# Expert tiles: the hidden activations turned by transposing DMAs as two 16-bit planes instead of by TensorE

**Profile.** The page is one execution under the profiler, slowest core; times in us unless marked ns, Lnnn a source line. Parts: engine busy times, 40 slices in busy tenths (PEclk is TensorE's granted clock), DMA queues, the critical chain, the costliest instruction groups (busy, mean ns, idle before and its releaser), DMA issues.

```text
span 999.2 us, 21674 instructions
## 1 busy us (share of the span) xinstructions
PE 990.3 (99%) x5854; PEld 854.5 (86%) x5855; DVE 403.2 (40%) x803; ACT 424.7 (43%) x727; POOL 204.7 (20%) x198
## 2 busy tenths in 40 slices
PE   9999999999999999999999999999999999999997
PEld 8889998998998998989888888888888888888886
DVE  3666632433433424446563222242366364222222
ACT  2247755555555555567522222232365453222221
POOL 4540000020110200200343222222222232222222
PEclk9999999999999999999999999999999999999999
DMA  9963440000000000053216222243266452212211
GB/s 304 298 221 127 153 174 1 1 32 1 1 32 0 0 31 0 32 191 127 86 52 221 67 63 63 68 159 118 88 242 249 136 178 61 74 55 63 63 44 35
DMA packets 48379, 97.66 MB, mean 98 GB/s; under 512 B 19389, under 2 KB 24893, under 8 KB 44224
## 3 DMA queue, kind: packets, MB, share of 16 engines
q1 hardware_dynamic: 25536, 68.59, 19.9%
q0 software_dynamic: 10992, 27.84, 8.9%
q10 hardware_dynamic: 11808, 0.68, 0.8%
HBM read 81.31 MB, written 20.37 MB: 102 GB/s over the span
## 4 chain that ended last, share of the span: by engine, by line
PE 97%; issue 1%; DVE 1%; ACTq 0%; ACT 0%; DMA 0%; DVEq 0%; POOL 0%; POOLq 0%
PE bank L822 28%; PE bank L824 28%; PE bank L823 28%; PE bank L968 3%; PE bank L719 2%; PE bank L914 2%; PE bank L730 2%; PE bank L745 1%; PE bank L872 1%; PE bank L782 1%; PE bank L700 1%; PE bank L879 0%; DMA square<-c_sq 0%; DVE sco L1356 0%; PE bank L685 0%
## 5 line engine op out<-in xcount | busy, mean ns | idle before, releaser
L822 PE MATMUL bank<-ew,xgT_hi 128*128 (+1 forms) x328 | 131.5, 401 | 0.0
L822 PE MATMUL bank<-xs_hi,mw 128*128 128x384 f32 x384 | 129.9, 338 | 0.0
L824 PE MATMUL bank<-xs_hi,mw 128*128 128x384 f32 x384 | 129.5, 337 | 0.0
L823 PE MATMUL bank<-xs_lo,mw 128*128 128x384 f32 x384 | 129.0, 336 | 0.0
L822 PE MATMUL bank<-ew,hT_hi 128*128 (+1 forms) x320 | 128.3, 401 | 0.2 <-DVE hT_lo L1638 0.2
L824 PE MATMUL bank<-ew,xgT_lo 128*128 (+1 forms) x328 | 128.1, 391 | 0.0
L823 PE MATMUL bank<-ew,xgT_hi 128*128 (+1 forms) x328 | 127.9, 390 | 0.0
L824 PE MATMUL bank<-ew,hT_lo 128*128 (+1 forms) x320 | 125.1, 391 | 0.0
L823 PE MATMUL bank<-ew,hT_hi 128*128 (+1 forms) x320 | 124.9, 390 | 0.0
L822 PE MATMUL bank<-mw,g_hi 128*128 128x512 f32 x288 | 114.6, 398 | 0.0
L824 PE MATMUL bank<-mw,g_lo 128*128 128x512 f32 x288 | 113.7, 395 | 0.0
(11 more groups left out here) (229 smaller groups left out, 1694.7 us busy)
## 6 DMA issues: line engine op xcount, KB each, us to landing
raw<-w_ex SPq DMA_DIRECT2D x32, 1024.0 KB, 4.8
stage<-w_ff SPq DMA_DIRECT2D x16, 512.0 KB, 3.3
out<-blank SPq DMA_DIRECT2D x3, 1536.0 KB, 11.2
x_rows<-x2sb SPq DMA_DIRECT2D x6, 768.0 KB, 3.6
kbuf<-kN SPq DMA_DIRECT2D x16, 256.0 KB, 5.2
vbuf<-vN SPq DMA_DIRECT2D x16, 256.0 KB, 6.0
qbuf<-qT SPq DMA_DIRECT2D x15, 256.0 KB, 5.6
kTd<-kT SPq DMA_DIRECT2D x9, 256.0 KB, 7.0
```

Source lines behind the costliest of these rows:

```text
L822: pe.matmul(o, a_hi, b_hi, start=first, stop=False)
L823: pe.matmul(o, a_hi, b_lo, start=False, stop=False)
L824: return pe.matmul(o, a_lo, b_hi, start=False, stop=last)
```

**Starting point.**

| what | before |
|---|---|
| time, median of three | 1000.28 us |
| span of the profiled execution | 999.2 us |
| TensorE matmuls busy | 990.3 us (99%) |
| VectorE busy | 403.2 us (40%) |
| ScalarE busy | 424.7 us (43%) |
| chain that ended last: share of TensorE | 97% |
| chain that ended last: line 968, the hidden transposes | 3% |
| 16 DMA engines busy, 791.41 to 803.67 us | 0.30 |
| granted TensorE clock, 640 to 920 us | 1.00 |
| ScalarE `hT_hi` from PSUM, 128x512 (line 1246), one | 596 ns |

**Computes.**

```python
def reference(**kwargs):
    ...
    attn_out = _attn_ref(**attn_kwargs)              # 4 x 8 heads x 576 x 64, decaying causal products
    B, H, S, D = attn_out.shape
    x = np.ascontiguousarray(attn_out.transpose(0, 2, 1, 3)).reshape(B * S, H * D)
    x = _moe_ref(x=x, **moe_kwargs)                  # softplus(x @ w_in) @ w_out, 512 -> 2048 -> 512
    return _moe2_ref(x=x, **moe2_kwargs)

def _moe2_ref(x, w_gate, w_noise, noise, w1, w2) -> np.ndarray:
    N, D = x.shape                                   # 2304 tokens, 512
    E = w_gate.shape[1]                              # 8 experts, hidden size 1024
    ...
    out = np.zeros((N, D), dtype=np.float32)
    for e in range(E):
        for k in range(2):
            mask = top2[:, k] == e
            if not mask.any():
                continue
            h = np.maximum(x[mask] @ w1[e], 0.0)
            out[mask] += top2_w[mask, k, None] * (h @ w2[e])
    return out.astype(np.float32)
```

**Patch.** In the tiles of the loop, from tile 2 up to the last but one, TensorE no longer turns the hidden values. ScalarE copies each PSUM half as 16-bit words into `flat`, the low words and the high words of the 512 values as two planes. The SyncE queue sends each half through a transposing DMA into `turned_h`. VectorE joins the two planes into fp32 words (`joined`, which lies in the same memory as `hT_lo`), ScalarE takes relu and the high part from there, VectorE relu and the low part. The first two tiles and the last keep TensorE's turns. The SyncE queue now issues the turns between the weight loads.

```diff
+        flat, _ = place("flat", [P, 2, 2, 512], U16, a)
         hid, a = place("hid", [P, F2], F32, a)
...
+        joined, _ = place("joined", [P, FT2, P], F32, a)
         hT_lo, a = place("hT_lo", [P, FT2, P], F32R, a)
...
+            def turn_hidden(g):
+                for h in range(2):
+                    if h == 0:
+                        alone(sp, flat_done, g - TURNED_FROM + 1)
+                    else:
+                        alone(sp, relu_done, g + 1)
+                    alone(sp, hid_joined, 2 * g + h - 1)
+                    sp.dma_start_transpose(turned_h[:, h, :, :], flat[:, h, :, :].rearrange("p t n -> p (t n)")
+                                           ).then_inc(ld_hid[h], 16)
+
+            load_weights(1, 0)
+            load_weights(0, 1)
+            sp.wait_ge(x2_stored, 16 * NCH)
+            turn_hidden(2)
...
+            with sp.Fori(1, prior) as i:
+                for g in (2 * i + 1, 2 * i + 2):
+                    turn_hidden(g + 1)
+                    load_weights(g + 1, 0)
+                    load_weights(g, 1)
...
             def step(i, s, this, after):
                 g = 2 * i + s
-                hidden_transpose(g)
                 expert_in(g + 1, 1 - s, *after)
                 tile_transpose(g + 2, s, i + 2)
                 expert_out(g, *this)
...
+            def flatten(g, h):
+                if h == 0:
+                    act.wait_ge(m1_half, g - TURNED_FROM + 1)
+                else:
+                    act.wait_ge(m1_done, g + 1)
...
+                nc.scalar.activation(flat[:, h, :, :], m1_ps[h].bitcast(U16).rearrange("p (n t) -> p t n", t=2),
+                                            ACT.Copy).then_inc(relu_done if h else flat_done, 1)
+
+            def split_joined(g):
+                for h in range(2):
+                    act.wait_ge(hid_joined, 2 * g + h + 1)
+                    nc.scalar.activation(hT_hi[:, 4 * h:4 * h + 4, :], joined[:, 4 * h:4 * h + 4, :], ACT.Relu
+                                         ).then_inc(hT_hi_done, 1)
...
-                split_hidden(g, g)
+                split_joined(g)
+                if not last:
+                    flatten(g + 1, 0)
                 split_weights(g + 1, 0)
                 split_tile(g + 2, s)
-                next_tile(i, s)
+                if last:
+                    relu(g + 1, TURNED_FROM)
+                else:
+                    flatten(g + 1, 1)
+                split_weights(g, 1)
+                next_rows(i, s)
...
+            def join_hidden(g):
+                for h in range(2):
+                    dve.wait_ge(ld_hid[h], (g - 1) * 16)
+                    if h == 0:
+                        dve.wait_ge(m2_done, g)
+                    out = joined[:, 4 * h:4 * h + 4, :].bitcast(U16).rearrange("p k (n t) -> p k n t", t=2)
+                    for t in range(2):
+                        last = dve.tensor_copy(out[:, :, :, t], turned_h[:, h, KT * t:KT * t + KT, :])
+                    last.then_inc(hid_joined, 1)
+                for h in range(2):
+                    k = slice(4 * h, 4 * h + 4)
+                    dve.wait_ge(hT_hi_done, 2 * g + h + 1)
+                    dve.scalar_tensor_tensor(hT_lo[:, k, :], joined[:, k, :], 0.0, as32(hT_hi[:, k, :]),
+                                             ALU.max, ALU.subtract).then_inc(hT_lo_done, 1)
+
             def step(i, s, end=False):
                 g = 2 * i + s
-                split_hidden(g)
+                join_hidden(g)
                 split_weights(g + 1, 0)
                 split_tile(g + 2, s)
                 split_weights(g, 1)
```

More of the change, by code:

```diff
@@ L23 @@
 U32 = mybir.dt.uint32
+U16 = mybir.dt.uint16
 ACT = mybir.ActivationFunctionType
@@ L177, in build @@
         assert a <= R_C
+        turned_h, _ = place("turned_h", [P, 2, 2 * KT, P], U16, a)
         hE_hi, a = place("hE_hi", [P, FT2, P], F32R, a)
@@ L237, in build @@
         assert a <= R_W
-        T_E, T_ROW, T_PAR, T_PAIR, T_TWO, T_PRIOR, T_PREV = range(7)
+        T_E, T_ROW, T_PAR, T_PAIR, T_TWO, T_PRIOR, T_PREV, T_BEFORE = range(8)
         T_FIRST, T_NEXT, T_SPLIT, T_LOAD = 0, 1, (2, 3), (4, 5)
@@ L251, in build @@
         LATE = 10
+        TURNED_FROM = 2
         bk = [bank(f"bank{i}") for i in range(4)]
@@ L320, in build @@
         m1_done, relu_done, hT_made = sem("m1_done"), sem("relu_done"), sem("hT_made")
+        m1_half, flat_done, hid_joined = sem("m1_half"), sem("flat_done"), sem("hid_joined")
+        ld_hid = [sem(f"ld_hid{h}") for h in range(2)]
         hT_hi_done, hT_lo_done, m2_done, y_done = (sem(n) for n in ("hT_hi_done", "hT_lo_done", "m2_done", "y_done"))
@@ L527, in _ @@
             pair = entry(sp, T_PAIR, 0, PAIR_LOW, PAIR_HIGH)
[L529 to L532, removed]
+            prior = entry(sp, T_PRIOR, 0, PAIR_LOW - 1, PAIR_HIGH - 1)
+            def turn_hidden(g):
[11 more added lines that the diff above has]
+            turn_hidden(2)
+            load_weights(2, 0)
+            load_weights(1, 1)
+            turn_hidden(3)
+            load_weights(3, 0)
+            load_weights(2, 1)
+            with sp.Fori(1, prior) as i:
[3 more added lines that the diff above has]
+                    load_weights(g, 1)
+            load_weights(2 * pair, 0)
+            load_weights(2 * pair - 1, 1)
             alone(sp, sent_y[0], pair * 16 + 16)
@@ L960, in expert_in @@
                 at_least(pe, relu_done, g)
-                expert_in_part(s, par, 0, range(KT))
+                expert_in_part(s, par, 0, range(KT)).then_inc(m1_half, 1)
                 expert_in_part(s, par, 1, range(KT)).then_inc(m1_done, 1)
@@ L1039, in _ @@
             pe.wait_ge(relu_done, 2)
-            expert_in_part(0, 0, 0, range(KT))
+            expert_in_part(0, 0, 0, range(KT)).then_inc(m1_half, 1)
             pe.wait_ge(tab_done, 1)
@@ L1065, in _ @@
             third = slot_of(2 * prior + 2)
-            hidden_transpose(2 * prior + 1)
             expert_in(2 * prior + 2, 0, *third)
@@ L1232, in _, with relu, split_hidden @@
             keep_x2(NCH - 1)
-            def relu(g):
+            def relu(g, free):
                 act.wait_ge(m1_done, g + 1)
-                at_least(act, hT_made, g)
+                act.wait_ge(hT_made, free)
                 nc.scalar.activation(hid[:, 0:512], m1_ps[0], ACT.Relu)
                 nc.scalar.activation(hid[:, 512:1024], m1_ps[1], ACT.Relu).then_inc(relu_done, 1)
-            def split_hidden(g, done=0, h_hi=hT_hi):
-                act.wait_ge(hT_made, g + 1)
+            def flatten(g, h):
[3 more added lines that the diff above has]
+                    act.wait_ge(m1_done, g + 1)
+                if isinstance(g, int) and g == TURNED_FROM:
+                    act.wait_ge(hT_made, TURNED_FROM)
+                nc.scalar.activation(flat[:, h, :, :], m1_ps[h].bitcast(U16).rearrange("p (n t) -> p t n", t=2),
[5 more added lines that the diff above has]
+                                         ).then_inc(hT_hi_done, 1)
+            def split_hidden(made, done=0, h_hi=hT_hi):
+                act.wait_ge(hT_made, made)
                 if done is not None:
@@ L1260, in split_weights, with next_rows, step @@
                                              raw[:, w], ACT.Copy).then_inc(w_hi_done[p], 1)
[L1262 to L1265, removed]
+            def next_rows(i, s):
                 alone(act, sent_y[1 - s], (i + s) * 16)
-                load_meta(act, meta_y, 1 - s, g + 1, ld_my[1 - s])
-            def step(i, s):
+                load_meta(act, meta_y, 1 - s, 2 * i + s + 1, ld_my[1 - s])
+            def step(i, s, last=False):
                 g = 2 * i + s
@@ L1315, in _ @@
             split_second(1, 0)
-            split_hidden(0, 0)
+            split_hidden(1, 0)
             relu_low(1)
@@ L1320, in _ @@
             split_second(1, 1)
-            split_hidden(1, 1)
-            relu(2)
+            split_hidden(2, 1)
+            flatten(2, 0)
+            flatten(2, 1)
             act.wait_ge(rec_sent, 16 * 2 * TJ * NCH)
@@ L1333, in _ @@
             act.wait_ge(tab2_done, 1)
-            with act.Fori(1, pair) as i:
+            prior = entry(act, T_PRIOR, 0, PAIR_LOW - 1, PAIR_HIGH - 1)
+            with act.Fori(1, prior) as i:
                 for s in range(2):
                     step(i, s)
-            split_hidden(2 * pair, None, hE_hi)
+            step(prior, 0)
+            step(prior, 1, True)
+            split_hidden(TURNED_FROM + 1, None, hE_hi)
             with act.If(entry(act, T_TWO, 0, 0, 1)):
                 split_weights(2 * pair + 1, 0)
-                next_tile(pair, 0)
-                split_hidden(2 * pair + 1, 2 * pair)
+                relu(2 * pair + 1, TURNED_FROM + 1)
+                split_weights(2 * pair, 1)
+                next_rows(pair, 0)
+                split_hidden(TURNED_FROM + 2, 2 * pair)
             alone(act, ld_mx[1], pair * 16 + 32)
@@ L1743, in _ @@
```

(6 more changed lines are left out.)

**Effect.** The kernel now needs 2.2% more time.

The kernel became slower: 1022.45 us (median of four runs, 1021.52 to 1023.44) against 1000.57 us before (four runs by now, where the section above has three), a ratio of 1.0217 with a 95% interval of 1.0203 to 1.0232. The profiled executions span 1021.3 and 999.2 us, so 22.1 us have to be found.

The account below looks back on a forecast made before the run. TensorE, with 97% of the chain of waits, was taken to bound the stage. From 1000.3 us, less 33.1 for removed turns, plus 7 for stalls and 6 for the first turn, came 980 us, range 968 to 1030 us.

Parts of the forecast that it names:

- the turns of the hidden values: On TensorE: 0.87 us a tile, taken out of 38 of 41 tiles, 33.1 us saved, all on the path.
- its deadline: Beside TensorE, quiet tiles: 5.9 us for add, joining and splits; first low part there after about 4.0 us, slack 2 us.
- the strongest way to the slower side: SyncE queue: transposing DMAs at 7 us each make a tile 14 us, kernel about 1066 us; slower overall had chance 0.32.
- the 2.6 us assumed: VectorE, each tile: four copies joining the planes, put at the 0.64 us of one low part.
- stalls in a dozen tiles: Tiles with weight splits or late old rows: about a microsecond of stall each, 7 us added for a dozen.
- one late add of VectorE's output: VectorE, tiles with weight splits or late old rows: add starts up to 3.1 us late, leaving about a microsecond of stall.
- The first turn behind weight loads: First turn, issued behind weight loads that wait for VectorE's splits: 6 us more, once.
- the time of one weight load: Weight loads ahead of the first turn: taken as 3.6 us each (14.58 / 4).
- The 0.9 us for a transposing DMA: Each half's turn: 256 KB at the weight loads' rate, an estimate; about 5 us available before it is wanted.

**Why the prediction was wrong.**

Predicted were 980 us, 968 to 1030 us as the range, and faster as the likelier side. Measured were 1022.45 us: inside the range, on the other side.

**What held.** TensorE did bound the stage before the change, and the turns of the hidden values were a pure cost on it. In the 20 quiet tiles of the loop, where no expert changes, the new path meets its deadline, as forecast: 11.57 us a tile instead of 12.26 us, and 11.40 us once the transposing DMAs were left out. The time of a single transposing DMA was not what made the kernel slower: issue to landing took 3.3 us in the median, where the strongest way to the slower side assumed 7 us for each; the longest took 7.3 us. VectorE's four copies, which join the planes, took 1.5 us, less than the 2.6 us assumed.

**The main cause.** The fifteen tiles in which experts change took 208.0 us instead of 184.3 us, where 171.2 us was the promise of the removed turns: 36.8 us too much, and the prediction had 7 us. That is the step that failed: stalls in a dozen tiles were priced as one late add of VectorE's output, about a microsecond each. (A dozen of them would be 12 us or more by that working, not 7; that too is far from 36.8.) The prediction looked at the deadline of one tile (5.9 us from the end of one second product to the start of the next, for the add, the join and the splits) with the other engines at their old places. It didn't follow the lap that the change closes. VectorE's join waits behind the weight splits and the add; ScalarE's high part, and everything behind it in ScalarE's order, now waits for the join; and VectorE's next weight split waits for ScalarE. In the tile with the longest such wait of TensorE one lap took 17.7 us. With VectorE's join and ScalarE's wait for it both removed, the fifteen tiles took 193.0 us, 15.0 us less and the largest share that one removal gave back; with only the four copies removed and the wait kept, 199.4 us. So the join and the wait for it are shown as the largest cause. That they act as a lap is read from the traces, and not shown by a run: with ScalarE's weight split moved ahead of its wait for the join the kernel took 1023.4 us, no less than before the move.

**The second cause.** The prediction counted the transposing DMAs as time to landing alone and gave their traffic no price. Without them the fifteen tiles took 198.8 us, 9.2 us less, the quiet tiles 3.2 us less, and the kernel 1012.1 us; that also saved the SyncE queue 1.24 us of issuing per turn, which isn't told apart. Without join and without traffic the fifteen took 182.9 us and the kernel 993.9 us, which is faster than before the change. Without the weight loads the fifteen took 201.4 us, 6.6 us less, and the kernel 1012.7 us.

**The start.** The first turn behind weight loads was seen, and sized at 6 us. The first two tiles took 37.7 us instead of 24.6 us less two turns of 0.87 us: 14.8 us too much. TensorE stood for 11.5 us and then ran at the lower level of its clock, 1.2 GHz (granted clock 0.50 from 538.4 to 543.3 us). The prediction also took 3.6 us (14.58 / 4) as the time of one weight load. The row of the kernel before gives the distance between four issues, each of which held the queue for about 0.34 us; one load landed 4.8 us after its issue in the median. The 0.9 us for a transposing DMA was worked out from that distance, and 3.3 us from issue to landing were measured. With the first turn issued ahead of the loads the stall split into 3.3 us and, one tile later, 9.5 us, and the kernel took 1022.4 us, no less than without that move; with no weight loads at all the two tiles took 32.9 us.

**The clock.** It had no term at all. After the longer stalls the granted clock fell: it averaged 0.82 over the first two tiles and 0.96 over the fifteen, where it had been 1.00 before. After a stall of 5.5 us it was 0.51 for the next 4.4 us; after one of 2.2 us it stayed at 1.00. Of the 36.8 us in the fifteen tiles 26.6 us are added idle time, and 10.2 us are the same matmuls taking longer. About 8.4 us of these 10.2 go with the lower clock, an estimate: the quiet tiles, at a clock of 1.00, took 0.12 us longer each as well, which is 1.8 us for fifteen.

**The sum as measured.** 38 turns of 0.87 us are -33.1 us; the start +14.8 us, the fifteen tiles +36.8 us, the twenty quiet ones 231.3 - (245.1 - 17.4) = +3.6 us. Together +22.1 us, which is the difference of the spans, 1021.3 - 999.2 us.

**What stays open.** With join and traffic gone the fifteen tiles still took 182.9 us against 171.2 us. 7.9 us of that are idle time, of which TensorE spent 6.3 us waiting for the low part of gathered rows. ScalarE's flattening (two copies of 1.0 us a tile, where relu took two of 0.6 us), the weight loads and the lower clock are left as candidates and weren't taken apart. Reads of table entries on ScalarE, most of the "issue" of 0.2 to 3 us before a weight split there, hold 22% of the chain that ended last in the fifteen tiles. They were in every kernel here, the one before too, and were not removed, so what they add to the lap isn't known.

**What to carry to other kernels.**

- When work leaves the bounding engine for two engines that run in order, price the whole lap between them in the tiles where they carry their heaviest other work, not the deadline of one quiet tile. A result that was released by the bounding engine and is now released by a helper ties the helpers to each other. Here VectorE's join and the wait for it cost 15.0 us in fifteen tiles, where 7 us had been allowed for all stalls in them.
- If reordering gains nothing, shorten the lap or cut a link. Here ScalarE's weight split moved ahead of its wait, the first turn issued ahead of the weight loads, and both together gained nothing (1022.4 to 1024.1 us); removing the join and its wait gained 15.1 us.
- A longer stall on TensorE can cost more than its length: the clock fell behind the stalls of 5.5 and 11.5 us here. A forecast of stalls needs that term, and it needs one for the bytes that a "free" engine moves.

**What the runs showed of the hardware.**

The transposing DMA. All instructions on its tile in the kernel after, duration in the queue, and time to landing:

```profile
L546 SPq DMA_TRANSPOSE turned_h<-flat x76: 1232/1242/4203, 529.0 to 994.4; - x76
...
DMA to landing us min/median/max: 3.1/3.3/7.3
```

Its share of the 16 DMA engines, from the queue's rows on the page before (in the section on queues) and after:

```profile
q1 hardware_dynamic: 25536, 68.59, 19.9%
```

```profile
q1 hardware_dynamic: 105792, 88.52, 29.9%
```

The 76 turns added 80256 packets, 1056 each. Their engine time is (0.299 x 1021.3 - 0.199 x 999.2) x 16 / 76 = 22.4 us for 256 KB. The weight loads of the kernel before took 16.4% of 16 engines over 359.2 us (640 us to the end) for 20 loads of 1 MB, 47.1 us each or 11.8 us for 256 KB. So a byte turned cost about twice the engine time of a byte loaded; what the turns cost the queue's other transfers is in the first figure too. The Trainium skill, "Advanced Engine Details and Errata", section "X-Bar Transpose (TRN2)", says that transposing DMAs on this chip are as fast as regular ones; by engine time, 22.4 against 11.8 us for 256 KB, the traces here don't agree. The Trainium skill, "VectorE: DVE Perf Modes", section "The three transpose paths", gives 1309 ns for one 128x128 block of 16-bit values by DMA; no run here turns a single block, and eight of them in one issue landed after 3.3 us.

TensorE at the end of a loop pass. In the quiet tiles of the kernel after, steps of 11.36 and about 11.8 us alternate, and the long ones hold the loop's branch. TensorE's weight loads there (PEld, bringing an operand into the array), with the transposing DMAs and then without them:

```profile
651.09 0.19 PEld L854 LDWEIGHTS bank<-ew,xgT_hi 128*128 128x128 f32 x1 [0.54 <-issue]
```

```profile
649.54 0.19 PEld L857 LDWEIGHTS bank<-ew,xgT_hi 128*128 128x128 f32 x1 [0.17 <-issue]
```

No instruction or semaphore that the profile shows ended that wait. Taking the transposing DMAs away cut it from 0.54 to 0.17 us in this place, from 0.54 to 0.59 us to 0.16 to 0.26 us in nearly all the others, and the long step to 11.4 to 11.5 us. That DMA traffic slows TensorE's supply of instructions at the branch would explain it; it is argued, not shown.
